# Attention pipeline: the gate product heads the step, and the logits transpose runs one step earlier

**Trace summary.** How to read it: one execution, slowest core, us unless ns; L and a number is a source line. 1 busy time by engine, 2 the same in 40 slices (tenths; PEclk the granted TensorE clock), 3 DMA queues, 4 the chain that set the end, 5 groups by cost and what they waited for, 6 DMA issues and landing times.

```text
span 701.3 us, 13203 instructions
## 1 busy us (share of the span) xinstructions
PE 663.9 (95%) x4903; PEld 555.2 (79%) x4903; DVE 468.5 (67%) x811; ACT 326.8 (47%) x509; POOL 125.6 (18%) x153
## 2 busy tenths in 40 slices
PE   4999965999999999996899999999999999999998
PEld 3778852899999999984688888878888887888886
DVE  4778867666567656757898886258878625887510
ACT  3445422555555555545455645244554525455321
POOL 7321122425444545440000000000000000000000
PEclk9999986999999999999999999999999999999999
DMA  8999954655765565566111111511111111110011
GB/s 301 411 335 325 363 193 176 231 196 194 236 221 194 184 229 202 189 219 233 37 60 61 60 36 71 179 46 61 60 62 32 73 61 45 61 61 30 1 54 67
DMA packets 34548, 102.57 MB, mean 146 GB/s; under 512 B 5644, under 2 KB 5772, under 8 KB 34384
## 3 DMA queue, kind: packets, MB, share of 16 engines
q1 hardware_dynamic: 30640, 96.04, 39.2%
q0 software_dynamic: 3296, 5.00, 2.0%
q10 hardware_dynamic: 576, 1.05, 0.4%
HBM read 89.20 MB, written 16.79 MB: 151 GB/s over the span
## 4 chain that ended last, share of the span: by engine, by line
PE 52%; DMA 2%; DVE 2%; ACT 1%; issue 1%; POOL 0%; SPq 0%; DVEq 0%; POOLq 0%; ACTq 0%
PE ps_c L1333 8%; PE ps_c L1334 8%; PE ps_c L1335 8%; PE ps_b L1333 5%; PE ps_b L1335 5%; PE ps_b L1334 5%; PE ps_f L1334 2%; PE ps_f L1333 2%; PE ps_f L1335 2%; PE ps_a L1333 2%; PE ps_a L1335 2%; PE ps_a L1334 2%; DMA x_in<-x_dram,idx_g 1%; DMA f_in<-x_dram 1%; PE ps_a L1395 0%
## 5 line engine op out<-in xcount | busy, mean ns | idle before, releaser
L991 DVE TENSOR_TENSOR w_lo<-raw,w_hi 128x1024 fp32r<-128x1024 f32 x66 | 82.4, 1258 | 52.6 <-ACT w_hi L650 52.6
L650 ACT ACTIVATE w_hi<-raw 128x1024 fp32r<-128x1024 f32 x67 | 71.0, 1059 | 61.1 <-PE ps_y L1335 50.5
L1333 PE MATMUL ps_c<-c_hi,u_lo 128*128 128x512 f32 x216 | 85.8, 397 | 4.9 <-DVE c_lo L1061 2.9
L1014 DVE TENSOR_TENSOR u_lo<-u_f,u_hi 128x1792 fp32r<-128x1792 f32 x27 | 54.7, 2025 | 52.0 <-ACT u_hi L640 48.1
L1334 PE MATMUL ps_c<-c_lo,u_hi 128*128 128x512 f32 x216 | 84.2, 390 | 0.0
L1335 PE MATMUL ps_c<-c_hi,u_hi 128*128 128x512 f32 x216 | 84.1, 389 | 0.0
L1333 PE MATMUL ps_h<-x_hi,w_lo 128*128 128x256 f32 x256 | 72.3, 283 | 0.6 <-DVE x_lo L998 0.3
L1335 PE MATMUL ps_h<-x_hi,w_hi 128*128 128x256 f32 x256 | 72.4, 283 | 0.0
L1334 PE MATMUL ps_h<-x_lo,w_hi 128*128 128x256 f32 x256 | 72.4, 283 | 0.0
L609 ACT ACTIVATE f_u<-ps_c 128x512 f32<-128x512 f32 x58 | 34.7, 598 | 67.5 <-PE ps_c L1335 65.2
L640 ACT ACTIVATE u_hi<-u_f 128x1792 fp32r<-128x1792 f32 x27 | 46.0, 1702 | 29.4 <-PE ps_c L1335 27.6
(11 more groups left out here) (217 smaller groups left out, 1453.4 us busy)
## 6 DMA issues: line engine op xcount, KB each, us to landing
raw<-wpack SPq DMA_DIRECT2D x67, 512.0 KB, 3.9
u_f<-wunit SPq DMA_DIRECT2D x27, 512.0 KB, 3.3
v_sb<-vW SPq DMA_DIRECT2D x32, 390.0 KB, 5.7
k_sb<-kT SPq DMA_DIRECT2D x32, 250.0 KB, 5.1
q_sb<-qT SPq DMA_DIRECT2D x16, 384.0 KB, 6.1
x_dram<-x_buf SPq DMA_DIRECT2D x4, 1536.0 KB, 10.5
out<-f_out SPq DMA_DIRECT2D x24, 256.0 KB, 2.0
f_in<-x_dram SPq DMA_DIRECT2D x2, 2048.0 KB, 9.1
```

The lines of the kernel that those rows point to most:

```text
L650: act.activation(w_hi[c % RING][:, :], raw[:, c % RAW, :], ACT.Copy).then_inc(s_whi, 1)
L991: dve.tensor_tensor(w_lo[c % RING][:, :], raw[:, c % RAW, :], w_hi[c % RING][:, :].bitcast(F32), ALU.subtract).then_inc(s_wlo, 1)
L1014: dve.tensor_tensor(u_lo[n % UBUF][:, 1:8, :], u_f[n % UBUF][:, 1:8, :], u_hi[n % 2][:, :, :].bitcast(F32), ALU.subtract).then_inc(s_ulo, 1)
L1333: pe.matmul(out_, a_lo, b_hi, start=first, stop=False, skip_group_check=goes_on)
```

**Starting point.**

| | before |
|---|---|
| median of 3 executions | 703.12 us (702.49 to 706.57) |
| the profiled execution's own time | 703.12 us |
| its span in the trace | 701.3 us |
| PE busy | 663.9 us (95%) |
| DVE busy | 468.5 us (67%) |
| ACT busy | 326.8 us (47%) |
| POOL busy | 125.6 us (18%) |
| 20 to 60 us, inside attention: PE, DVE, ACT busy; DMA share | 38.61, 30.49, 19.27 of 40 us; 0.98 |
| 60 to 100 us, the rest of attention: PE, DVE, ACT busy; DMA share | 37.33, 29.34, 18.55 of 40 us; 0.82 |

**Task.**

```python
# B, H, S, D, MEM = 4, 8, 768, 64, 8 ; chunks of 32 queries
for c in range(S // 32):                       # attention: each chunk sees 8 memory keys
    q_c    = q[:, :, 32*c : 32*c + 32]         # and its own keys, 16 to the left, 8 to the right
    k_full = concat(mem_k, k[:, :, max(0, 32*c - 16) : min(S, 32*c + 40)])
    v_full = concat(mem_v, v[:, :, max(0, 32*c - 16) : min(S, 32*c + 40)])
    out[:, :, 32*c : 32*c + 32] = softmax(q_c @ k_full.T / 8) @ v_full
x = out.transpose(0, 2, 1, 3).reshape(3072, 512)

do     = x @ w_skip > 0                        # mixture of experts, top 1 of 8
logits = x[do] @ w_gate                        # w_skip and w_gate are the 9 used columns of w9
e      = argmax(logits)
x[do] += softmax(logits)[e] * (relu(x[do] @ w1[e]) @ w2[e])

h   = max(x @ w1, x @ w2, x @ w3)              # second layer
out = h @ w_out
```

**Modification.** The gate product of group s-4 moves from the third to the first place of TensorE's step. The copy of its result to `part` moves to the head of VectorE's step. The logits transpose and the copy of its result run for group s-4 in place of s-5, so that the pipeline has one step less at its end (`LAG` 4 in place of 5). Nothing that is computed changes.

```diff
--- before.py
+++ after.py
@@ -24,7 +24,7 @@
 TPG = 3
 GROUPS = S // P // TPG
 GPB = PAIRS * GROUPS
-LAG = 5
+LAG = 4
 NPAIR = B * PAIRS
 SETS = PAIRS
 BLOCK = CHUNK + MEM
@@ -841,6 +841,12 @@
                     .then_inc(s_logc, 1)
 
             def attend(b, s):
+                if at := behind(b, s, 4):
+                    g, n, of = at
+                    j, u = g // GROUPS, g % GROUPS
+                    if j == PAIRS - 1:
+                        dve.wait_ge(s_part, n + 1)
+                        dve.tensor_copy(part[:, u, :], ps_part[u][0:TPG * W9, 0:P]).then_inc(s_partc, 1)
                 if at := behind(b, s, 0):
                     g, n, _ = at
                     dve.wait_ge(s_score, n + 1)
@@ -878,12 +884,6 @@
                                       .to_broadcast([P, TPG, 2, D]), ALU.mult).then_inc(s_xn, 1)
                 if at := behind(b, s, 4):
                     g, n, of = at
-                    j, u = g // GROUPS, g % GROUPS
-                    if j == PAIRS - 1:
-                        dve.wait_ge(s_part, n + 1)
-                        dve.tensor_copy(part[:, u, :], ps_part[u][0:TPG * W9, 0:P]).then_inc(s_partc, 1)
-                if at := behind(b, s, 5):
-                    g, n, of = at
                     if g // GROUPS == PAIRS - 1:
                         copy_logits(of, g % GROUPS)
 
@@ -1215,6 +1215,18 @@
         def _(pe):
 
             def attend(b, s):
+                if at := behind(b, s, 4):
+                    g, n, of = at
+                    j, u = g // GROUPS, g % GROUPS
+                    if isinstance(b, int) and n == 0:
+                        pe.wait_ge(s_w9, 16)
+                    pe.wait_ge(s_xTc, n + 1)
+                    if j == 0 and not (isinstance(b, int) and b == 0):
+                        pe.wait_ge(s_logc, of * GROUPS - GROUPS + u + 1)
+                    for t in range(TPG):
+                        last = pe.matmul(ps_part[u][t * W9:(t + 1) * W9, 0:P], w9_sb[:, j, :], xT[:, t * P:(t + 1) * P],
+                                         start=(j == 0), stop=(j == PAIRS - 1))
+                    last.then_inc(s_part, 1)
                 if at := behind(b, s, 0):
                     g, n, _ = at
                     j, u = g // GROUPS, g % GROUPS
@@ -1244,18 +1256,6 @@
                                              probT[:, t, CHUNK * r:CHUNK * (r + 1)],
                                              v_sb[j][:, :, c, :], start=True, stop=True)
                     last.then_inc(s_o, 1)
-                if at := behind(b, s, 4):
-                    g, n, of = at
-                    j, u = g // GROUPS, g % GROUPS
-                    if isinstance(b, int) and n == 0:
-                        pe.wait_ge(s_w9, 16)
-                    pe.wait_ge(s_xTc, n + 1)
-                    if j == 0 and not (isinstance(b, int) and b == 0):
-                        pe.wait_ge(s_logc, of * GROUPS - GROUPS + u + 1)
-                    for t in range(TPG):
-                        last = pe.matmul(ps_part[u][t * W9:(t + 1) * W9, 0:P], w9_sb[:, j, :], xT[:, t * P:(t + 1) * P],
-                                         start=(j == 0), stop=(j == PAIRS - 1))
-                    last.then_inc(s_part, 1)
                 if at := behind(b, s, 3):
                     g, n, of = at
                     j, u = g // GROUPS, g % GROUPS
```

**Forecast.** The prediction took TensorE to set the pace of the attention stage. A stall of 0.32 us in about 29 steps gives 9.3 us, less some 0.8 us for covered waits: 711.6 us, range 708.3 to 714.5.

**Outcome.** New time over old: 1.0081, so slower.

The change makes the kernel slower by a little under one per cent: 710.16 us (median of 7 runs, 709.23 to 711.79) against 704.17 us for the kernel before (7 runs in the same comparison, 702.49 to 707.24). The ratio is 1.0081, 95% interval 1.0056 to 1.0105. A second comparison of the same two kernels, on another occasion, gave 709.77 against 704.38 us, a ratio of 1.0073, interval 1.0042 to 1.0103.

A forecast was written before the change was run, and what follows sets the result against it.

The forecast's parts named there:

- The stall of 0.32 us a step: Head of TensorE's attention step: gate product 1.12 us after row transposes, against 0.80 us before; 0.32 us lost.
- TensorE works from one step to the next without a pause: Attention stage: TensorE never idles in its 2.57 us step, so the step becomes about 2.9 us.
- The prediction's sum: Attention stage: about 29 steps with 0.32 us more each, 9.3 us, less some 0.8 us.
- strongest way to the other side: Attention step: quicker copy or release, or covered waits; only 0.1 us a step lost, about 706 us; chance 0.17.
- The 0.8 us: Attention steps: taken off the 9.3 us for steps already losing time in waits that the stall can cover.
- the shorter lag brings nothing at the end: End of the attention pipeline: only a nearly empty step goes, the last chain stays, the end keeps its length.
- the growth of a step: Attention stage: 0.32 us more in each of about 29 steps, 9.3 us in all.
- what is given back: Attention stage: some 0.8 us in all, for existing waits that the stall can cover.
- slower by over 1%: Whole kernel: the outcome slower, chance 0.80, against 0.17 for within 1% and 0.03 for faster.

**Why the prediction was nearly right, and why it was too high.**

The kernel got slower because TensorE, which sets the pace of the attention stage, now needs ScalarE's copy of the transposed rows at the head of each step, 0.33 us before it can be there: a step that took 2.52 or 2.57 us takes 2.80 us. That is shown by taking the wait away with the product left in its new place (it read a copy made a whole step earlier, from one of two buffers): the step fell from 2.80 to 2.48 us and the kernel took 703.55 us against 704.79 before. And it is shown by putting the product back alone, the rest of the change kept: 704.92 against 704.79 us.

- The stall of 0.32 us a step, predicted from the last step of the old pipeline, was right. In the changed kernel the gate product starts 1.13 us after the row transposes, where the next step's first product started after 0.80 us before: 0.33 us.
- That TensorE works from one step to the next without a pause, so that the whole stall is added and the step becomes about 2.9 us, was not right. The step is 2.81 us on average against 2.57 before, 0.24 us more and not 0.32. In the old order the product with V waited in each step for ScalarE's probability copy: it started 0.05 to 0.1 us after the end of that copy (in one step at 74.87 us, after 74.82), and no earlier in the two last steps that have no scores before it (1.56 and 1.51 us after the row transposes, as in the steady steps). A gate product at the head of the step runs inside that wait, and the 54 small matmul records take 1.67 us instead of 1.72 to 1.77. With the stall taken away and the product left at the head, the mean step is 2.50 us against 2.57 (without the two long steps of each and the first step, which has no gate product), so this is worth about 0.07 us a step. No run changed the probability copy alone. The prediction's sum took off only 0.8 us in all for covered waits; its strongest way to the other side, that covered waits leave only 0.1 us a step, was right in kind and too large.
- The 0.8 us were too little for a second reason. Two steps of the old kernel had stops of 0.5 to 0.7 us in the middle of TensorE's scores, in both of its profiles, and were 0.7 to 1.0 us too long; in the changed kernel they are absent, in both of its profiles. That gives back 1.8 us. Why they vanish is open; writing out the second pass of the loop left them in place.
- That the shorter lag brings nothing at the end was right as far as the chain of the last group goes: 2.51 us from the last row transposes to the routing, against 2.50. But two steps before it, which have no scores, became shorter by 0.42 us together. That comes from the place of the product, which there fits into the wait for the probability copy: with the product put back and the short lag kept they took 2.57 and 2.52 us, as before.
- The sum in the steps: 28 steps of 0.24 us (2.81 less 2.57, the means without the stops) are 6.7 us, less 1.8 and 0.4 it is 4.4 us, and the traces have 84.78 against 80.38 us. The prediction had 9.3 less 0.8, 8.5 us. The terms that were mis-sized are the growth of a step (9.3 predicted, 6.7 measured) and what is given back (0.8 predicted, 2.2 measured).
- 4.4 us of 704 is 0.6%; the two comparisons gave 0.81 and 0.73% (6.0 and 5.4 us), with intervals that both hold 0.6%. Whether the 1.0 to 1.6 us beyond it belong to the change is not settled. The first profile had it before the first row transposes (0.8 us) and after the last (0.7 us), but unchanged code scatters more than that: over all eight profiles of this study, the first row transposes lie between 16.68 and 18.57 us, and two profiles of the kernel before have 603.5 and 606.4 us behind the last.
- The forecast time of 711.6 us was 1.4 us above the median, and the measured time lies inside the range of 708.3 to 714.5; but "slower by over 1%" was given 0.80, and it was about 0.8%. The closeness is partly luck. The forecast added 8.5 us to 703.12 us, the median before as it then stood; in the comparison that median was 704.17 us, and the added time was 6.0 us. The 4.4 us that the steps lost, put on 703.12, give 707.5 us, which is below the range.
- What the prediction did not see at all is what the rest of the change is for. With the product moved alone and the old lag kept, the kernel took 715.56 us: six times TensorE waited some 0.8 us more, because a new batch's first gate product had to wait for VectorE to copy out the logits of the last. The shorter lag and the earlier copy save those 5 us. They act only against a wait that the move itself brings.

**What to carry to other kernels.**

In an in-order software pipeline, the place of an instruction in the step is its slack: work that reads what another engine makes from the end of the last step belongs behind work that reads older data. The distance between producer and consumer can be read beforehand from a step in which nothing stands between them, such as the last one; here it gave the stall to 0.01 us. Before multiplying it by the number of steps, ask what else in the step had waits of its own that the new one absorbs: of 0.33 us only 0.24 arrived, and single long steps vanished. Such a wait can be found in the same way: if an instruction starts at the same distance in a step that lacks the work before it, that work did not set its start.

**What the runs showed of the hardware that was not expected.**

- TensorE stopped for 0.3 to 1.1 us in the middle of a run of small independent products, with no wait in the profile, twice in each profile of the kernels with steps of 2.5 to 2.6 us, between 31 and 44 us of the span, and not in those with steps of 2.80 us (one such kernel had one step of 3.06 us). Written-out code that ran for the first time somewhat later brought only one longer step, by 0.22 us.
- A wait can stand in the timeline without idle time. In the steady steps of the kernel before, the product with V has no idle time printed before it (74.87 us), although it starts with the end of ScalarE's copy (74.82 us); the modelled ends of the scores before it, 0.86 us from their start at 74.17 us, reach beyond its start. In a step without scores the same wait is printed, with 0.63 us (at 95.28 us).
- From the end of ScalarE's copy to the start of the product that reads it, TensorE needed 0.05 to 0.06 us (98.84 to 98.89 us before, 72.68 to 72.74 us after).
